# Key maxima spread by VectorE instead of TensorE, and a first stage with queries ahead of values

**Profiler page.** One profiled execution on the slowest core, in us unless ns is written; L12 is line 12 of the kernel. 1 busy time (PEld: TensorE's weight loads), 2 busy tenths in 40 slices (PEclk: granted clock), 3 DMA queues, 4 the chain that ended last, 5 costly groups with the idle time before them and its releaser, 6 DMA issues.

```text
span 1299.5 us, 19829 instructions
## 1 busy us (share of the span) xinstructions
PE 1271.7 (98%) x7498; PEld 1052.6 (81%) x7498; DVE 604.8 (47%) x1585; ACT 439.4 (34%) x984; POOL 222.2 (17%) x250
## 2 busy tenths in 40 slices
PE   7999999999999999999999999999889999999998
PEld 7878888888888888888888888888768888888876
DVE  5665464465464464464464323213454444444352
ACT  3462131131131131131131111121456656656565
POOL 2531000000000000000000000021645435535221
PEclk9999999999999999999999999999999999999999
DMA  8741631621621621711721311502112012011002
GB/s 175 176 101 55 140 50 25 144 43 28 143 42 31 141 41 33 148 31 35 143 34 34 67 35 33 121 25 61 62 38 74 11 64 74 22 53 38 25 13 74
DMA packets 256700, 87.15 MB, mean 67 GB/s; under 512 B 199521, under 2 KB 244577, under 8 KB 256609
## 3 DMA queue, kind: packets, MB, share of 16 engines
q1 hardware_dynamic: 251920, 84.71, 28.2%
q10 hardware_dynamic: 4688, 1.18, 0.6%
HBM read 49.16 MB, written 19.92 MB: 53 GB/s over the span
## 4 chain that ended last, share of the span: by engine, by line
PE 90%; DVE 5%; issue 1%; ACT 1%; DMA 1%; SPq 1%; POOL 0%; DVEq 0%; ACTq 0%
PE hb L1293 30%; PE yb L1373 30%; PE sc L1293 15%; PE tb L1506 4%; PE ob L1523 3%; PE sc L1493 3%; PE pa L1310 3%; PE pa L1301 1%; DVE prob L1237 1%; DMA qx<-in_q_dram 1%; SPq L480 1%; PE pa L1322 0%; DVE kmx L1049 0%; DVE rrec L1215 0%; DVE qmx L1041 0%
## 5 line engine op out<-in xcount | busy, mean ns | idle before, releaser
L793 ACT ACTIVATE hid_hi<-hb 128x512 fp32r<-128x512 f32 x144 | 86.0, 597 | 625.3 <-PE hb L1293 625.3
L1097 DVE SCALAR_TENSOR_TENSOR hid_lo<-hb,hid_hi 128x512 fp32r<-128x512 f32 x144 | 99.6, 692 | 415.0 <-ACT hid_hi L793 415.0
L1293 PE MATMUL hb<-xn_hi,w_hi 128*128 128x512 f32 x576 | 230.3, 400 | 0.8 <-issue 0.8
L1373 PE MATMUL yb<-hid_hi,w_hi 128*128 128x512 f32 x576 | 227.2, 394 | 0.0
L1293 PE MATMUL hb<-xn_lo,w_hi 128*128 128x512 f32 x576 | 224.6, 390 | 0.0
L1293 PE MATMUL hb<-xn_hi,w_lo 128*128 128x512 f32 x576 | 224.5, 390 | 0.0
L1373 PE MATMUL yb<-hid_hi,w_lo 128*128 128x512 f32 x576 | 224.4, 390 | 0.0
L1373 PE MATMUL yb<-hid_lo,w_hi 128*128 128x512 f32 x576 | 224.0, 389 | 0.0
L1293 PEld LDWEIGHTS hb<-xn_hi,w_hi 128*128 128x128 f32 x576 | 108.1, 188 | 28.4 <-issue 5.0
L1293 PEld LDWEIGHTS hb<-xn_lo,w_hi 128*128 128x128 f32 x576 | 108.2, 188 | 23.0 <-issue 1.7
L1293 PEld LDWEIGHTS hb<-xn_hi,w_lo 128*128 128x128 f32 x576 | 108.1, 188 | 23.0
(11 more groups left out here) (198 smaller groups left out, 1927.5 us busy)
## 6 DMA issues: line engine op xcount, KB each, us to landing
qx<-in_q_dram SPq DMA_DIRECT2D x32, 288.0 KB, 5.2
ksb<-in_k_dram SPq DMA_DIRECT2D x8, 1024.0 KB, 5.7
stage<-in_moe_w_ch_dram SPq DMA_DIRECT2D x16, 512.0 KB, 3.9
xn_lo<-ksb SPq DMA_DIRECT2D x128, 64.0 KB, 2.0
y_scratch<-ysb SPq DMA_DIRECT2D x32, 256.0 KB, 2.9
ysb<-xsb SPq DMA_DIRECT2D x128, 64.0 KB, 2.1
out_dram<-osb SPq DMA_DIRECT2D x32, 256.0 KB, 2.0
y_in<-y_scratch SPq DMA_DIRECT2D x28, 288.0 KB, 3.6
```

Source lines behind the costliest of these rows:

```text
L793: act.activation(HID[f % 2][0][:], hb[f % 2][:], ACT.Relu).then_inc(sems["hhi_a"], 1)
L1097: dve.scalar_tensor_tensor(out=lo[:], in0=hb[f % 2][:], scalar=0.0, in1=plain(hi[:]), op0=ALU.max, op1=ALU.subtract).then_inc(sems["hlo_v" ...
L1293: ins = pe.matmul(dst, l, r, start=(n == 0), stop=(n == len(terms) - 1))
L1373: ins = pe.matmul(yb[j][:], l, r, start=(f == 0 and m == 0 and not first), stop=(f == FT - 1 and m == 2), skip_group_check=True)
```

**Starting point.**

| | before |
|---|---|
| median of three runs | 1304.03 us (1303.48 to 1305.65) |
| profiled execution | 1301.34 us, its span 1299.5 us |
| TensorE matmul busy | 1271.7 us (98%) |
| VectorE busy | 604.8 us (47%) |
| ScalarE busy | 439.4 us (34%) |
| GpSimd busy | 222.2 us (17%) |
| chain that ended last | TensorE 90%, VectorE 5%, issue, ScalarE, DMA and the SyncE queue 1% each |

**Reference program.**

```python
# 1: linear attention: softmax of q over a row, of k over the whole sequence
q_s = exp(q - max(q, -1)); q_s /= sum(q_s, -1) + 1e-9
k_s = exp(k - max(k, axis=2)); k_s /= sum(k_s, axis=2) + 1e-9
x = q_s @ (k_s.T @ v)                     # per batch and head
# 2: normalisation and feed-forward with residual
xn = (x - mean) / sqrt(var + 1e-6) * g_ln
x = x + relu(xn @ w_ch1) @ w_ch2          # 512 -> 2048 -> 512
# 3: four experts of causal softmax attention, two chosen per token
logits = x @ w_gate                       # top 2 of 4, softmax weights
out = sum_e w_e * softmax(mask(q_e @ k_e.T / 8)) @ v_e @ wo[e]
```

**Change tried.** For all sequences but the first, `kmaxT` and `kbc` are replaced by one step `ktop` on VectorE, and the subtraction reads its result from SBUF. For the first sequence the values are loaded behind the queries on the same queue, the small vector g_ln goes to ScalarE's queue, two of the four transposes of the queries stand ahead of the normalisation of the key sums, the first product of the first chunk is made in two halves of 256 columns, and a filler loop of TensorE has 19 matmuls in place of 10. The weighted sums of the third layer are the same in both kernels.

```diff
-        ORDER = ["kmx0", "kmx1", "kmaxT", "kbc", "ksub0", "ksub1", "qmax", ...
-        HALF = dict(zip(ORDER, (3, 4, 6, 7, 8, 9, 10, 11, 11, 12, 13, 14,
+        ORDER = ["kmx0", "kmx1", "ktop", "ksub0", "ksub1", "qmax", ...
+        HALF = dict(zip(ORDER, (3, 4, 6, 8, 9, 10, 11, 11, 12, 13, 14,
...
-        FIRST_T = [yb[2], yb[3], hb[0], hb[1]]
+        FIRST_T = [yb[2], yb[3], yb[0], hb[1]]
...
 # sync
             load_k((0, 0))
             load_q((0, 0))
-            sp_.dma_start(gsb[:], g_ln...)
+            load_v((0, 0))
...
 # scalar
             act.wait_ge(k_in, 32)
-            for t in range(NT):
-                act.dma_start(VS[0][0 : ROWS[t], t, :, 0:HD], v_tile((0, 0), t)).then_inc(v_in, 16)
+            act.dma_start(gsb[:], g_ln...)
...
 # vector
+            def all_tops(st):
+                top, NB = ktop[st[1]], D // 32
+                kpart, kall = [kmx[st[1]][:, n * NB : (n + 1) * NB] for n in (0, 1)]
+                kquad = kmx[st[1]][0:32, 2 * NB : 6 * NB].rearrange("p (a b) -> p a b", b=NB)
+                need(dve, "kmx_v", st, 4)
+                then(dve.transpose(top[:], kmx[st[1]][:]))
+                need(dve, "ktop_v", st, 1)
+                then(dve.tensor_reduce(kpart, top[:].rearrange("p (b r) -> p b r", r=32), AX.X, ALU.max))
+                need(dve, "ktop_v", st, 2)
+                for a in range(4):
+                    then(dve.tensor_copy(kquad[:, a, :], kpart[32 * a : 32 * a + 32]))
+                need(dve, "ktop_v", st, 6)
+                then(dve.tensor_reduce(kall[0:32], kquad.rearrange("p a b -> p b a"), AX.X, ALU.max))
+                need(dve, "ktop_v", st, 7)
+                for a in range(1, 4):
+                    then(dve.tensor_copy(kall[32 * a : 32 * a + 32], kall[0:32]))
+                need(dve, "ktop_v", st, 10)
+                then(dve.transpose(top[:].rearrange("p (b r) -> p b r", r=32), kall.rearrange("p (b o) -> p b o", o=1).to_broadcast([P, NB, 32])))
...
             for s in ("kmx0", "kmx1", "kmaxT", "ksub0", "ksub1", "qmax", "qsub0"):
                 step(s, START)
+            turn_queries(START, (0, 1))
             normalize_kv(START, FIRST_KV)
-            step("qT", START)
+            turn_queries(START, (2, 3))
...
 # tensor
             def mlp1(c, f, first):
+                if f == 0 and first:
+                    for n in range(2):
+                        r = slice(n * 2 * P, (n + 1) * 2 * P)
+                        need(pe, "xnlo_v", c, 2 * n + 2)
+                        ins = products(hb[0][:, r], [... the same twelve terms, columns r ...])
+                    ins.then_inc(sems["mlp1"], 1)
+                    return
...
-            keep_clock(10, yb[1])
+            keep_clock(19, yb[1])
```

More of the change, by code:

```diff
@@ L185, in program @@
             ("kmx_v", 4, 4),
+            ("ktop_v", 11, 11),
             ("kmax_v", 1, 1),
@@ L414, in program @@
                 (wvg_in[:], WVG[0][:], WVG[1][:])]
-        FIRST_KV, FIRST_X, FIRST_T = yb[0], [YB[:, 2:4, :], HB, PA, YB[:, 0:2, :], PA], [yb[2], yb[3], hb[0], hb[1]]
+        FIRST_KV, FIRST_X, FIRST_T = yb[0], [YB[:, 2:4, :], HB, PA, YB[:, 0:2, :], PA], [yb[2], yb[3], yb[0], hb[1]]
         KVW = HP * (HD + 1)
@@ L421, in program @@
         block = ctx.enter_context(nc.Block())
-        ORDER = ["kmx0", "kmx1", "kmaxT", "kbc", "ksub0", "ksub1", "qmax", "qsub0", "qsub1", "kv", "qT", "kvn",
+        ORDER = ["kmx0", "kmx1", "ktop", "ksub0", "ksub1", "qmax", "qsub0", "qsub1", "kv", "qT", "kvn",
                  "X0", "X1", "X2", "X3", "X4", "ln", "xn", "T0", "T1", "L0", "L1"]
-        HALF = dict(zip(ORDER, (3, 4, 6, 7, 8, 9, 10, 11, 11, 12, 13, 14,
+        HALF = dict(zip(ORDER, (3, 4, 6, 8, 9, 10, 11, 11, 12, 13, 14,
                                 15, 16, 17, 18, 19, 20, 21, 22, 23, 29, 30)))
@@ L557, in _ @@
             load_q((0, 0))
-            sp_.dma_start(gsb[:], g_ln.rearrange("(k p) -> p k", p=P), allow_slow_non_contiguous=True).then_inc(g_in, 16)
+            load_v((0, 0))
             for n in range(EARLY):
@@ L822, in _ @@
             act.wait_ge(k_in, 32)
-            for t in range(NT):
-                act.dma_start(VS[0][0 : ROWS[t], t, :, 0:HD], v_tile((0, 0), t)).then_inc(v_in, 16)
+            act.dma_start(gsb[:], g_ln.rearrange("(k p) -> p k", p=P), allow_slow_non_contiguous=True).then_inc(g_in, 16)
             act.wait_ge(kmax_h, 1)
@@ L989, in tokens, with turn_queries @@
                     dve.sem_inc(sems["bst_v"], 1)
+            def turn_queries(st, pairs):
+                for g in pairs:
+                    need(dve, "qexp_a", st, g + 1)
+                    dve.transpose(q_part(g), q_part(g)).then_inc(sems["qT_v"], 1)
             def inverse_deviation(st):
@@ L1006, in inverse_deviation, with then @@
                 dve.tensor_tensor(w, r0, w, ALU.mult).then_inc(sems["rst_v"], 1)
+            def all_tops(st):
+                n = [0]
+                def then(ins):
+                    n[0] += 1
+                    ins.then_inc(sems["ktop_v"], 1)
+                top, NB = ktop[st[1]], D // 32
[15 more added lines that the diff above has]
+                then(dve.transpose(top[:].rearrange("p (b r) -> p b r", r=32), kall.rearrange("p (b o) -> p b o", o=1).to_broadcast([P, NB, 32])))
             def step(s, st):
@@ L1032, in step @@
                     ).then_inc(sems["diag_v"], 1)
+                if s == "ktop":
+                    all_tops(st)
                 if s in ("ksub0", "ksub1"):
-                    need(dve, "kmax_b", st, 1)
+                    if is_first(st):
+                        need(dve, "kmax_b", st, 1)
+                    else:
+                        need(dve, "ktop_v", st, 11)
                     for t in ((0, 1), (2,) if is_first(st) else (2, 3, 4))[int(s[4])]:
-                        top = pa[1][0 : ROWS[t], :].rearrange("p (h d) -> p h d", h=H)
+                        top = (pa[1] if is_first(st) else ktop[st[1]])[0 : ROWS[t], :].rearrange("p (h d) -> p h d", h=H)
                         dve.tensor_tensor(k_tile(t), k_tile(t), top, ALU.subtract).then_inc(sems["ksub_v"], 1)
@@ L1058, in step @@
                 if s == "qT":
-                    for g in range(HP):
-                        need(dve, "qexp_a", st, g + 1)
-                        dve.transpose(q_part(g), q_part(g)).then_inc(sems["qT_v"], 1)
+                    turn_queries(st, range(HP))
                 if s[0] == "X":
@@ L1130, in _ @@
             START = (0, 0)
+            dve.sem_inc(sems["ktop_v"], 11)
             for s in ("kmx0", "kmx1", "kmaxT", "ksub0", "ksub1", "qmax", "qsub0"):
                 step(s, START)
+            turn_queries(START, (0, 1))
             normalize_kv(START, FIRST_KV)
-            step("qT", START)
+            turn_queries(START, (2, 3))
             for t in range(CT):
@@ L1326, in step @@
                     need(pe, "ones_g", st, 1)
-                    need(pe, "diag_v", st, 1)
                     for t in range(NT):
@@ L1344, in mlp1 @@
                     piece_done(pe, 2 * (f // PW))
-                if f == 0:
+                if f == 0 and not first:
                     need(pe, "xnlo_v", c, CT)
@@ L1350, in mlp1 @@
                 cols = slice(f * P, (f + 1) * P)
+                if f == 0 and first:
+                    for n in range(2):
+                        r = slice(n * 2 * P, (n + 1) * 2 * P)
+                        need(pe, "xnlo_v", c, 2 * n + 2)
+                        ins = products(hb[0][:, r], [t for kt in range(KT) for t in
+                                                     ((wh[:, kt, cols], xh[:, kt, r]), (wh[:, kt, cols], xl[:, kt, r]), (wl[:, kt, cols], xh[:, kt, r]))])
+                    ins.then_inc(sems["mlp1"], 1)
+                    return
                 terms = [t for kt in range(KT) for t in
```

**After the run.** Run time went down by 0.76%.

| | before | after |
|---|---|---|
| median | 1303.76 us (1303.21 to 1305.65, 4 runs) | 1293.12 us (1292.37 to 1294.90, 4 runs) |
| profiled execution | 1301.34 us, span 1299.5 us | 1293.54 us, span 1291.7 us |
| first hid_lo starts at | 49.9 us | 48.5 us |
| last hid_lo starts at | 896.2 us | 887.4 us |
| from there to the end | 403.3 us | 404.3 us |

The ratio is 0.9924, with a 95% interval of 0.9906 to 0.9941: faster by 10.6 us, the interval being 7.7 to 12.3 us. The two traces differ by less, 7.8 us, because the profiled execution of before was itself 2.4 us under the median of its kernel, and that of after 0.4 us above its own. The three last rows of the table divide the span: 1.4 us were won ahead of the first hid_lo, 7.4 us between the first and the last (846.3 against 838.9 us), and 1.0 us was lost in the third layer, which the change does not touch.

A forecast was written before the change was run, and what follows sets the result against it. TensorE was taken to bound the kernel, with the first stage bound by a chain through DMA, VectorE and ScalarE. The terms 9.6 + 1.3 + 0.6 = 11.5 us led from 1304.0 to 1292.5 us, range 1290 to 1296.5.

The forecast's parts named there:

- term of 9.6 us for seven stages: Feed-forward chunks: turning and spreading the key maxima leaves TensorE's path in seven stages, 7 x 1.37 = 9.6 us saved.
- TensorE would not notice the work on VectorE: Feed-forward chunks: VectorE has 4.79 us idle there and the maxima are used a half step later, so no new wait.
- the size of the new step: VectorE in the chunks: two transposes, a reduction of 128x512 and eight small ops take some 3.5 us in all.
- the forecast's slower case: Seven chunks: eleven dependent VectorE ops take some 10 us, hold up hid_lo, stop TensorE about 3 us each; about 1313 us; slower: 0.03.
- TensorE never wait in the feed-forward chunks: Kernel before: TensorE is busy in 98% of the span and never waits in the nine feed-forward chunks.
- term of 1.3 us for the queries: First stage: with queries loaded ahead of values, their reduction's 2.09 us DMA wait goes, of which 1.3 us counts.
- the milder miss: First stage: values and weights, now behind the queries in one queue, come late and eat its 1.9 us.
- term of 0.6 us for the first product in halves: First product: in halves it begins some 0.8 us sooner, pays a little for shorter matmuls, so 0.6 us gained.

**Why the prediction was right.**

The forecast was 1292.5 us (1290 to 1296.5), the measured time 1293.12 us, against 1303.76 us before. Taken together the forecast held; two of its steps did not, and their misses point in the same direction.

**Where the time went: seven spreadings less on TensorE.** The main cause is that TensorE, which bounds the feed-forward chunks, no longer turns the key maxima of the next sequence and spreads them with a product of ones. Before, two hid_lo (the low part of a hidden tile, which VectorE makes after each first-layer product, in TensorE's rhythm) stood 6.81 us apart around that work and 5.44 us elsewhere; after, in the second chunk, 5.44 us in both places. So it cost 1.37 us each time. With the spreading moved and the first stage left as it was, the kernel took 1293.79 us against 1303.24 us on the same chip, nearly all of the gain. With the spreading moved in only six of the seven stages, the stretch from the first to the last hid_lo fell by 8.2 us, which is six times 1.37 us.

**The term of 9.6 us for seven stages was too large: 7.4 us in the trace.** The step that failed is that TensorE would not notice the work on VectorE and no new wait would come. It was argued from the second chunk, where VectorE was idle for 4.79 us in that place, and the size of the new step was right: 3.5 us were forecast, 3.83 us measured. It held in six stages. In the first chunk GpSimd makes the low parts of the weights, in ops of about 2.4 us, and two small copies of the new step from SBUF to SBUF took 2.07 and 2.33 us beside them, where such a copy takes 0.17 us elsewhere. The whole step took 7.9 us there (64.46 to 72.37 us), not far from the 10 us that the forecast's slower case had feared for every chunk. The delay went on through the exponentials and hid_hi (the high part) on ScalarE, and TensorE waited 2.4 us for hid_lo, until 90.2 us. That stage thus lost 2.4 - 1.37 = 1.0 us, and 8.2 - 1.0 = 7.2 us is what the traces show within 0.2 us. With TensorE spreading that one sequence the wait was gone, in a run whose first stage ended 1.3 us later; so that run alone would leave an early first stage as another cause. Two things rule it out. Counted from the first hid_lo, the hid_lo just ahead of the step comes at 15.4 us in all six traces, whether the first one starts at 48.4 or at 49.9 us; and with the copies written as reductions over one element, behind a first stage as early as that of the whole change, the hid_lo that TensorE waits for comes at 39.31 instead of 40.91 us, the wait fell to 0.8 us, and the three ops took 0.55 us in place of 4.63 us although GpSimd worked at the same time. The forecast also had TensorE never wait in the feed-forward chunks before the change; the trace of before has one wait there, 1.4 us for the normalised key sums at 95.0 us, and the change left it as it was (1.5 us).

The Trainium skill states this rule in SBUF — State Buffer, section "Who interferes with whom": copies between SBUF tiles in a 2-port mode, and `tensor_tensor` with both inputs in SBUF beside a GpSimd op that reads SBUF, contend with GpSimd for a shared port pair, and "the other **fully blocks** (not throttle)", while `tensor_reduce` on trn2 never contends. This case agrees in all three: copies held for 2.07 and 2.33 us, subtractions 4.45 us instead of 3.07 us, reductions not at all. That the copies ran in a 2-port mode is not shown by any trace. By that rule the forecast would have been 9.6 us less a wait in the one chunk where GpSimd is busy.

**The term of 1.3 us for the queries failed as it was argued; what it was to bring came to 0.65 us, by another way.** The forecast was that the reduction of the queries would no longer wait 2.09 us for its DMA, and that 1.3 us of this would count. The wait did go: the reduction starts at 16.45 us instead of 19.74 us. But the values, now behind the queries in one queue, let TensorE begin the key sums at 22.35 us instead of 20.58 us, and the first normalisation of token sums on VectorE starts at 30.87 us instead of 30.30 us. The path had moved to the values, which is the milder miss that the forecast had named. What made up for it was not forecast: a tiny op of the row statistics, 128x4, had taken 1.39 us beside GpSimd (from 38.98 to 40.37 us before, GpSimd being busy to 40.34 us) and now takes 0.17 us, since the queries are finished earlier, ScalarE reaches the weights 3.2 us earlier (24.94 against 28.13 us), and GpSimd is done with them by 37.2 us, before that op starts at 39.55 us. Together the two give 0.65 us in this pair of traces: the normalisation of the rows starts at 41.07 us instead of 41.72 us.

**The term of 0.6 us for the first product in halves was about right.** From the start of that normalisation to the first matmul of the second hidden tile's product it took 7.33 us before and 6.56 us after, 0.77 us less; the four traces with the halves show 6.56 to 6.58 us and the two without them 7.33 and 7.34 us.

**The first stage as a whole** moved the time from 1303.24 to 1302.67 us when it was changed alone (ratio 0.9993, interval 0.9980 to 1.0006), which is not told apart from nothing. Single traces of it differ by more than the change brings, since the granted clock falls in it at different places, as the next but one section shows.

**Why the total was still met.** The traces bear out 7.4 us in the chunks and 1.4 us in the first stage (0.65 and 0.77 us), 8.8 us together, against 11.5 us forecast; the medians differ by 10.6 us, within an interval of 7.7 to 12.3 us. The 8.8 us lie in that interval as the 11.5 us do, so part of the agreement of the forecast with the median is luck. Two terms came out smaller than forecast, 7.4 for 9.6 us and 0.65 for 1.3 us, and the median did not show it. What makes up the remaining 1.8 us between the traces and the medians is not settled: the stretch behind the last hid_lo, where nothing was changed, varied from 403.3 to 408.9 us over six traces, with the lowered clock of one of them (0.89 and 0.86 between 1240 and 1280 us) at the upper end.

**What to carry to other kernels.**

Before work is moved to an engine because it is idle at one place, look at every place where the step will run, and at what the neighbour engine does there: here six stages gained 1.37 us each and the seventh lost 1.0 us, because GpSimd worked beside it. Small VectorE copies between SBUF tiles are the ones to watch beside long GpSimd ops; a reduction over one element did the same work here without being held. And when a load is brought forward in a queue, ask what the one that now stands behind it will hold up.

**What the runs showed of the hardware.**

A copy of 0.17 us took more than ten times its length beside GpSimd: 2.07 and 2.33 us, ending as the GpSimd ops of about 2.4 us end. With the copies written as reductions, the transpose of VectorE (0.71 us), the reductions (0.55 us for three), and hid_lo with its first input in PSUM (0.69 us) kept their length beside the same GpSimd ops.

In the first stage the granted clock differed between runs of nearly the same program. Windows of the kernel before and then of the kernel after, over the spreading of the first sequence's key maxima (length, busy time of TensorE, weight load, VectorE, ScalarE, GpSimd, granted clock, DMA share, GB/s):

```profile
12.00:13.50 1.50, 1.50 (x9) 1.50 (x9) 1.30 (x2) 0.00 (x0) 0.00 (x0) 0.50 1.42 211
13.50:15.60 2.10, 2.10 (x7) 1.23 (x7) 0.00 (x0) 0.46 (x1) 0.00 (x0) 0.55 1.43 184
```

```profile
12.00:13.50 1.50, 1.33 (x13) 1.14 (x12) 1.38 (x2) 0.00 (x0) 0.00 (x0) 1.00 1.46 177
13.50:15.60 2.10, 2.10 (x7) 1.14 (x8) 0.94 (x2) 0.09 (x1) 0.00 (x0) 1.00 1.10 166
```

Before, TensorE had been idle for 2.0 us while VectorE made the key maxima, and was then granted 0.50 of the clock, the lower of its two levels (1.2 GHz of 2.4 GHz); VectorE got the spread maxima at 15.77 us. After, it had been idle for 1.3 us, the clock stayed at 1.00, and they came at 14.65 us. The change is not the reason for the shorter idle time: the 24 filler products ahead of it, the same in both kernels, ended at 9.21 us before and at 10.00 us after. With the copies as reductions TensorE was again idle for 2.1 us there, and again the clock was at 0.50. At the key sums the clock fell in three traces, behind 2.5, 2.7 and 3.0 us of idle time, and stayed in the whole change behind 2.6 us. Such a fall made the key sums take 3.90 to 4.23 us in place of 2.70 us, and the spreading 3.1 us in place of 1.9 us. So it costs 1.2 to 1.5 us where it lies on the path, as much as the traces give for the whole change of the first stage.
